# Attention and two gated layers on one core: the mask table written by GpSimd, and the first streamed pair turned ahead of the first gate

## The chip, the cores and the metric

The kernel runs on one core of a Trainium2 chip. The metric is the time of one execution on the device in microseconds (us), lower is better. Engines are named as the profile has them: PE (TensorE matmuls), PEld (its weight loads), ACT (ScalarE), DVE (VectorE), POOL (GpSimd) and SP (SyncE, which here only issues DMAs).

## The reference

Inputs are q, k and v of shape 4 x 8 x 576 x 64, in float32. Two attentions are added. One is local: a query sees only keys fewer than 4 positions away. The other works on q, k and v averaged over groups of 4 positions, and each of its rows is repeated 4 times. The result is laid out as 2304 tokens of 512 features and goes through two layers.

```python
mask = np.abs(pos[:, None] - pos[None, :]) < factor          # factor = 4
scores = np.where(mask, scale * q @ k.T, -1e9)
out_local = softmax(scores) @ v
out_up = np.repeat(softmax(scale * q_d @ k_d.T) @ v_d, factor, axis=2)
x = (out_up + out_local)                                      # 2304 x 512
h = x @ w_in;  x = (h * np.clip(h + 3, 0, 6) / 6) @ w_out     # 512 -> 2048 -> 512
h = max(x @ w1, x @ w2, x @ w3);  out = h @ w_out             # 512 -> 768 -> 512
```

## The kernel before, in words

The work is written out by hand: every engine has its own list of instructions in a fixed order, and semaphores order the engines among each other. An engine that waits holds up all that stands behind in its list.

Attention is done for 16 pairs of heads, n = 0 to 15. Pairs 0 to 3 (batch 0, `PAIRS` = 4) are done first, in an opening that is scheduled by hand: they share the work tiles a, b, c and again a. The other twelve are "streamed": their steps are spread over the slots of the first layer (two slots for each of its steps s), at the offsets in `STAGES`, by the function `attend` of each engine. Pair 4 starts at slot 0, and its offsets 1, 2, 3 and later fall into the first few steps.

For pairs 0 to 3, PE transposes q and k into PSUM (`turn_q`, `turn_k`), ACT copies them to SBUF (`copy_q`, `copy_k`), DVE sums groups of 4 columns (`pool_q`, `pool_k`), PE makes the local scores (`scores_local`) on top of a mask in bfloat16 (`maskb`, added by matmul), DVE takes the row maximum and subtracts it, ACT exponentiates, DVE inverts the sums, POOL multiplies by them (`norm_local`, `norm_down`) and adds groups of v (`sum_v`), PE transposes the weights and multiplies with v, and DVE adds up the result (`put_x`, which makes `x`).

For pairs 4 to 15, q and k are loaded in blocks of 32 and DVE transposes them itself (`turn_q` L1566, `turn_k` L1574), and DVE adds a float32 mask, `mask`, to the scores (`mask_local` L1588). `mask` is used from pair 4 on only. It is built from `bands`, three columns of band patterns that POOL writes first (affine selects, L744 to L755) and that lie inside the tile `lp_c`, which pair 2 writes for the first time in `sub_masked(2)`. Before, ACT copies `bands` to `mask` with one instruction for the whole table (L1411) and four small ones for the ends of the sequence (L1416, the list `ENDS`). These five stand between the last DMA that ACT issues, `load_k(2)`, and its first copy, `copy_q(0)`. DVE builds `maskb` from the same `bands` (L1804, L1810).

Every float32 product is made of three matmuls of rounded halves (`three`, L891 to L893): ACT writes the high half (`split_high`, `gate_high`, `high_w1`), DVE or POOL the low one (`split_low` L1679, `gate_low` L1719 on DVE; `low_w1` L798 on POOL). In the first layer step s has PE's `hidden(s)`, ACT's `gate_relu(s)` (L1337), DVE's `gate(s)` (L1712), ACT's `gate_high(s)`, DVE's `gate_low(s)`, and PE's `add_out(s)`. In `add_out(0)` the second output block uses the PSUM bank of `hidden(1)`, so PE waits there for `gate(1)`.

SP loads q and k of pair 4 (`load_qv(PAIRS)`, `load_kb(PAIRS)`) during the opening, in a fixed order with the weights of the first layer.

Of the kernel before, what the change touches and what calls it, by code (L numbers as in the profile page):

```python
# [7 lines left out]
ACT = mybir.ActivationFunctionType  # L8
# [5 lines left out]
P = 128  # L14
# [47 lines left out]
def attention_moe_kernel(  # L62
# [18 lines left out]
    PAIRS = H // 2  # L81
# [8 lines left out]
    KW = 64  # L90
    QW = 58
    NT = 10
    TPH = NT // 2
# [12 lines left out]
    def at_tile(h, i):  # L106
# [8 lines left out]
    ENDS = [(h, x, t, 1 + i // (NT - 1)) for h in range(2) for i in (0, NT - 1) for x in range(2) for t in range(TPH)  # L115
            if tile_of(h, x, t) == i]
# [134 lines left out]
    mask = work("mask", [P, 2, TPH, KW])  # L251
# [4 lines left out]
    with ExitStack() as ctx:  # L256
# [62 lines left out]
        bands = work_c.lp[:, 0, 0:3]  # L319
# [83 lines left out]
        s_mask = sem("s_mask")  # L403
        s_bands = sem("s_bands")
# [323 lines left out]
        def _(pool):  # L728
            g = nc.gpsimd
# [15 lines left out]
            for i in range(2):  # L745
                rows = bands[i * KW:(i + 1) * KW]
# [5 lines left out]
            for i, base, way in ((1, -HALO, 1), (2, S - 1 + HALO - QW * (NT - 1), -1)):  # L752
                mine = g.affine_select(out=bands[:, i], in_=bands[:, i], compare_op=ALU.is_ge, fill=NEG_RAW, base=base,
                                       pattern=[[way, KW]], channel_multiplier=0)
                mine.then_inc(s_bands, 1)  # L755

            def sum_v(n):
                to, t = land(n), tiles(n)

                pool.wait_ge(to.s_v4, 32 * turn_of(n))  # L760
                g.tensor_tensor(to.v4[:, :, :, 0:2, :].rearrange("r t h j d -> r (t h) (j d)"),
                                to.v4[:, :, :, 0:2, :].rearrange("r t h j d -> r (t h) (j d)"),
                                to.v4[:, :, :, 2:4, :].rearrange("r t h j d -> r (t h) (j d)"),
                                ALU.add).then_inc(s_vpart, 1)
                pool.wait_ge(s_vpart, n + 1)
                if before(n) >= 0:

                    pool.wait_ge(s_pvd, before(n) + 1)
                g.tensor_tensor(t.vd[:].rearrange("r t (h d) -> r (t h) d", h=2),
                                to.v4[:, :, :, 0, :].rearrange("r t h d -> r (t h) d"),  # L770
                                to.v4[:, :, :, 1, :].rearrange("r t h d -> r (t h) d"),
                                ALU.add).then_inc(s_vd, 1)
# [459 lines left out]
        def _(act):  # L1232
            fn = nc.scalar.activation
# [163 lines left out]
            def load_k(n):  # L1397
# [8 lines left out]
            fn(warm[:], half[:], ACT.Exp)  # L1406
            load_k(1)
            load_k(2)

            act.wait_ge(s_bands, 2)  # L1410
            fn(mask[:].rearrange("p h t w -> p (h t) w"), bands[:, 0].unsqueeze(1).to_broadcast([P, 2 * TPH, KW]),  # L1411
               ACT.Copy).then_inc(s_mask, 1)
            act.wait_ge(s_mask, 1)
            for head, side, at, end_of in ENDS:
                rows = slice(side * KW, (side + 1) * KW)
                fn(mask[rows, head, at], bands[rows, end_of], ACT.Copy).then_inc(s_mask, 1)  # L1416
            act.wait_ge(s_zero, 1)
            copy_q(0)
            copy_k(0)
# [116 lines left out]
        def _(dve):  # L1536
            vec = nc.vector

            def pool_q(n):
                t = tiles(n)  # L1540

                if n < PAIRS:
                    dve.wait_ge(s_cqk, 4 * n + 2)
                else:
                    dve.wait_ge(s_turn, 2 * (n - PAIRS) + 1)
                vec.tensor_reduce(t.qd[:], t.qT[:, 0:S].rearrange("p (n f) -> p n f", f=FACTOR),
                                  AX, ALU.add).then_inc(s_pool, 1)
# [11 lines left out]
            def turn_q(n):  # L1559

                to, t = land(n), tiles(n)

                dve.wait_ge(to.s_q, 32 + 64 * (n - PAIRS + 1))
                dve.wait_ge(s_sl, n)
                dve.wait_ge(s_pool, 2 * n)
                vec.transpose(t.qT[:, 0:S], q_blocks[:].rearrange("p n d -> p (n d)")).then_inc(s_turn, 1)  # L1566

            def turn_k(n):
                to, t = land(n), tiles(n)

                dve.wait_ge(to.s_k, 32 + 64 * (n - PAIRS + 1))
                dve.wait_ge(s_sl, n)
                dve.wait_ge(s_pool, 2 * n)
                vec.transpose(t.kT[:, HALO:HALO + S], k_blocks[:].rearrange("p n d -> p (n d)")).then_inc(s_turn, 1)  # L1574
# [42 lines left out]
            def sub_masked(n):  # L1617
                t = tiles(n)

                dve.wait_ge(s_lmax, n + 1)  # L1620
                for h, src in enumerate((t.ba, t.bb)):
                    mine = vec.tensor_tensor(
                        t.lp[:, h], src[:, 0:TPH * KW].rearrange("p (t w) -> p t w", w=KW),
                        t.lnm[:, h * TPH:(h + 1) * TPH].unsqueeze(2).to_broadcast([P, TPH, KW]), ALU.add)
                mine.then_inc(s_lsub, 1)
# [49 lines left out]
            def split_low(c, b, p):  # L1675
                lo, hi, at = part(c, b)

                dve.wait_ge(s_xh, SPLIT_NO[(c, b, p)])
                vec.tensor_tensor(xs1[c % 2][:, 1, p, at:at + hi - lo], x[:, p, lo:hi],  # L1679
                                  xs1[c % 2][:, 0, p, at:at + hi - lo].bitcast(F32), ALU.subtract).then_inc(s_xl, 1)  # L1680

            def attend(slot):
                early, late = splits_of(slot)
                for one in early:
                    split_low(*one)
                for n, i in at_slot(slot):
                    if i == STAGES[0]:
                        turn_k(n)
                        pool_q(n)
                        pool_k(n)  # L1690
                    if i == 4 and n + 1 < NP:
                        turn_q(n + 1)
                    if i == STAGES[1]:
                        mask_local(n)
                        max_local(n)
                        sub_local(n)
                    if i == STAGES[2]:
                        max_down(n)
                        scale_max(n)
                        inverse_local(n)  # L1700
                    if i == STAGES[2] + 1:
                        inverse_down(n)
                    if i == STAGES[4]:
                        put_x(n)
                for one in late:
                    split_low(*one)

            def gate(s):
                n = N1[s // F1]

                dve.wait_ge(s_relu, s + 1)
                vec.scalar_tensor_tensor(out=gated(s), in0=gated(s), scalar=1.0, in1=hidden_bank(s)[:, 0:n],  # L1712
                                         op0=ALU.min, op1=ALU.mult).then_inc(s_g, 1)

            def gate_low(s):
                n = N1[s // F1]

                dve.wait_ge(s_gh, s + 1)
                vec.tensor_tensor(gs[:, s % 2, 1, 0:n], gated(s), gs[:, s % 2, 0, 0:n].bitcast(F32),  # L1719
                                  ALU.subtract).then_inc(s_gl, 1)  # L1720
# [87 lines left out]
            for head, side, at, end_of in ENDS:  # L1808
                rows = slice(head * KW, (head + 1) * KW)
# [35 lines left out]
            split_low(0, 0, 2)  # L1845
            put_x(3)
            split_low(0, 0, 3)
            gate(0)
            gate_low(0)
            turn_q(PAIRS)  # L1850
            for s in range(STEPS):
                c, f = divmod(s, F1)
                if s + 1 < STEPS:
# [156 lines left out]
```

## Time and profile before

| | |
|---|---|
| median of 3 runs | 769.44 us (769.42 to 769.51) |
| the profiled execution | 769.99 us, of which its span is 768.2 us |
| PE busy | 753.4 us, 98% of the span |
| DVE, ACT, POOL busy | 436.2, 287.1, 212.2 us |

The span is the time from the first to the last instruction that the profile shows. The opening is the stretch up to about 45 us, in which only pairs 0 to 3 and the first matmuls of the first layer run. Lines of a timeline give the start in us, the duration in us, the engine, the line of the kernel, the operation, and what it writes and reads; "[0.35 <-DMA ...]" is the time that the engine sat idle before the instruction and what ended it. Durations include a tail that overlaps the next instruction of the same engine. Buffer names lose their numbers: `w` and `xs` stand for `w1` and `xs1`, `lp_c` also for `bands`, which lies in it.

### The profile page before, as it was taken

To read this page: it belongs to the slowest core of one execution; us is meant where nothing else is said; L and a number is where in the kernel's file an instruction comes from. 1 tells how busy PE (TensorE), PEld (TensorE's weight loads), DVE (VectorE), ACT (ScalarE), POOL (GpSimd) and SP (SyncE) were. 2 spreads that over 40 slices of the span, in tenths; PEclk is the share of its full clock that TensorE was granted. 3 is DMA by queue.
4 is the path that set the end of the run, shared out by engine and by line. 5 is a ranking of instruction groups with operands and counts; after the bars stand their busy time and mean duration, and the time that the engine had idled before them with its cause. 6 is when DMAs were issued, how large, how long until landed. Compare 5 with 4: busy or idle time off the path is not lost.

```text
span 768.2 us, 13345 instructions
## 1 busy us (share of the span) xinstructions
PE 753.4 (98%) x5238; PEld 667.9 (87%) x5238; DVE 436.2 (57%) x828; ACT 287.1 (37%) x627; POOL 212.2 (28%) x269
## 2 busy tenths in 40 slices
PE   7899999999999999999999999999999999999998
PEld 5667878878787778878999999999989999899996
DVE  6778566466546654663446746266671655535650
ACT  5745555343333334333435435223241222412211
POOL 4957765322022112201157640022200111011110
PEclk9999999999999999999999999999999999999999
DMA  9986533222321430201437885787014750137202
GB/s 191 193 235 152 105 59 64 49 80 55 65 39 26 119 64 21 46 19 55 178 129 281 323 317 188 283 318 280 6 41 141 271 192 1 56 127 282 98 4 80
DMA packets 123851, 100.48 MB, mean 131 GB/s; under 512 B 89996, under 2 KB 108428, under 8 KB 123788
## 3 DMA queue, kind: packets, MB, share of 16 engines
q1 hardware_dynamic: 120236, 98.75, 42.4%
q10 hardware_dynamic: 3552, 0.89, 0.7%
q8 instruction: 41, 0.67, 0.4%
q14 instruction: 22, 0.18, 0.1%
HBM read 73.66 MB, written 25.95 MB: 130 GB/s over the span
## 4 chain that ended last, share of the span: by engine, by line
PE 87%; DVE 4%; POOL 4%; ACT 2%; DMA 2%; issue 1%; ACTq 0%; SPq 0%; POOLq 0%; DVEq 0%
PE bank L891 28%; PE bank L892 27%; PE bank L893 27%; DMA t_scratch<-pl 2%; PE bank L1031 1%; PE bank L1008 1%; PE bank L953 1%; PE bank L997 1%; PE bank L983 1%; PE bank L970 1%; POOL pl L854 1%; POOL dp_a L790 1%; POOL w L798 1%; ACTq L1401 0%; DVE rg L1712 0%
## 5 line engine op out<-in xcount | busy, mean ns | idle before, releaser
L893 PE MATMUL bank<-xo,wt 128*128 128x384 f32 x378 | 126.3, 334 | 0.0
L891 PE MATMUL bank<-xo,wt 128*128 128x384 f32 x378 | 126.3, 334 | 0.0
L892 PE MATMUL bank<-xo,wt 128*128 128x384 f32 x378 | 126.3, 334 | 0.0
L891 PE MATMUL bank<-xs,w 128*128 128x512 f32 (+1 forms) x320 | 120.7, 377 | 1.6 <-POOL w L798 0.7
L891 PE MATMUL bank<-gs,w 128*128 128x512 f32 (+1 forms) x320 | 120.3, 376 | 0.9 <-DVE y L1726 0.5
L1712 DVE SCALAR_TENSOR_TENSOR rg<-rg,bank 128x512 f32<-128x512 f32 (+1 forms) x80 | 50.6, 633 | 122.4 <-ACT rg L1337 122.0
L893 PE MATMUL bank<-xs,w 128*128 128x512 f32 (+1 forms) x320 | 117.8, 368 | 0.0
L892 PE MATMUL bank<-gs,w 128*128 128x512 f32 (+1 forms) x320 | 117.7, 368 | 0.0
L892 PE MATMUL bank<-xs,w 128*128 128x512 f32 (+1 forms) x320 | 117.7, 368 | 0.0
L893 PE MATMUL bank<-gs,w 128*128 128x512 f32 (+1 forms) x320 | 117.6, 368 | 0.0
L1337 ACT ACTIVATE rg<-bank,half 128x512 f32<-128x512 f32 (+1 forms) x80 | 51.6, 644 | 150.1 <-PE bank L893 150.0
L1719 DVE TENSOR_TENSOR gs<-rg,gs 128x512 fp32r<-128x512 f32 (+1 forms) x80 | 62.3, 779 | 33.0 <-ACT gs L1343 32.8
L891 PEld LDWEIGHTS bank<-xo,wt 128*128 128x128 f32 x378 | 70.9, 188 | 0.1
L892 PEld LDWEIGHTS bank<-xo,wt 128*128 128x128 f32 x378 | 70.9, 188 | 0.1
L893 PEld LDWEIGHTS bank<-xo,wt 128*128 128x128 f32 x378 | 70.9, 188 | 0.0
L891 PEld LDWEIGHTS bank<-xs,w 128*128 128x128 f32 x320 | 60.1, 188 | 11.3 <-issue 1.7
L891 PEld LDWEIGHTS bank<-gs,w 128*128 128x128 f32 x320 | 60.0, 188 | 11.1 <-issue 2.3
L893 PEld LDWEIGHTS bank<-xs,w 128*128 128x128 f32 x320 | 60.1, 188 | 7.8
L893 PEld LDWEIGHTS bank<-gs,w 128*128 128x128 f32 x320 | 60.1, 188 | 7.8
L892 PEld LDWEIGHTS bank<-xs,w 128*128 128x128 f32 x320 | 60.1, 188 | 6.7
L892 PEld LDWEIGHTS bank<-gs,w 128*128 128x128 f32 x320 | 60.1, 188 | 6.6
L1343 ACT ACTIVATE gs<-rg 128x512 fp32r<-128x512 f32 (+1 forms) x80 | 47.0, 588 | 46.3 <-DVE rg L1712 46.3
(252 smaller groups left out, 1124.4 us busy)
## 6 DMA issues: line engine op xcount, KB each, us to landing
wt<-t_scratch SPq DMA_DIRECT2D x19, 1792.0 KB, 7.7
t_scratch<-ph SPq DMA_DIRECT2D x9, 896.0 KB, 3.6
t_scratch<-pl SPq DMA_DIRECT2D x9, 896.0 KB, 5.9
b_raw<-in_moe_w_dram SPq DMA_DIRECT2D x9, 512.0 KB, 4.0
xr<-x_scratch SPq DMA_DIRECT2D x3, 1536.0 KB, 11.0
out_dram<-o_sb SPq DMA_DIRECT2D x18, 256.0 KB, 2.0
w_raw<-in_moe_w_in_dram SPq DMA_DIRECT2D x16, 256.0 KB, 4.0
w_raw<-in_moe_w_out_dram SPq DMA_DIRECT2D x16, 256.0 KB, 5.6
```

Of the source, the lines that this page charges most:

```text
L790: mine = g.tensor_tensor(dp[:, a:b], dp[:, a:b], t.dinv[:, a:b].unsqueeze(2).to_broadcast([DT, b - a, SD]), ALU.mult)
L798: mine = g.tensor_tensor(w1[:, f, 1, 2 * i:2 * i + 2], w1_raw[f][:, 2 * i:2 * i + 2], w1[:, f, 0, 2 * i:2 * i + 2].bitcast(F32), ALU.subtract)
L854: g.tensor_tensor(low[:, o], pl_sum[b % 2][:, o], high[:, o].bitcast(F32), ALU.subtract).then_inc(s_tl2, 1)
L891: mm(dst, w[0], m[0], start=start, stop=False, skip_group_check=True)
L892: mm(dst, w[0], m[1], start=False, stop=False, skip_group_check=True)
L893: return mm(dst, w[1], m[0], start=False, stop=stop, skip_group_check=True)
L953: mine = mm(dst[x * KW:(x + 1) * KW, i * KW:(i + 1) * KW], t.qT[rows, a:a + KW], t.kT[rows, a:a + KW], start=n >= PAIRS, stop=True, skip_g ...
L970: mine = mm(dst[0:DT, i * SD:(i + 1) * SD], t.qd[rows, i * DT:(i + 1) * DT], t.kd[rows, :], start=True, stop=True)
L1337: fn(gated(s), hidden_bank(s)[:, 0:n], ACT.Relu, bias=half[:, 0:1], scale=1.0 / 6.0).then_inc(s_relu, 1)
L1343: fn(gs[:, s % 2, 0, 0:n], gated(s), ACT.Copy).then_inc(s_gh, 1)
L1712: vec.scalar_tensor_tensor(out=gated(s), in0=gated(s), scalar=1.0, in1=hidden_bank(s)[:, 0:n], op0=ALU.min, op1=ALU.mult).then_inc(s_g, 1)
L1719: vec.tensor_tensor(gs[:, s % 2, 1, 0:n], gated(s), gs[:, s % 2, 0, 0:n].bitcast(F32), ALU.subtract).then_inc(s_gl, 1)
```

## The change

POOL copies `bands` to `mask`, right after it has made `bands`, and waits after each of the five copies; ACT's five instructions go. DVE waits for the last copy before `sub_masked(2)` overwrites `lp_c`. On DVE, `turn_q(PAIRS)` moves from behind `gate_low(0)` to ahead of `gate(0)`; `turn_k(PAIRS)` moves from behind `gate(1)` to the same place; `pool_q(PAIRS)` moves from behind `gate(1)` to between `gate(0)` and `gate_low(0)`. `pool_k(PAIRS)` stays.

```diff
@@ POOL, behind the affine selects that make bands
+            pool.wait_ge(s_bands, 2)
+            g.tensor_copy(mask[:].rearrange("p h t w -> p (h t) w"),
+                          bands[:, 0].unsqueeze(1).to_broadcast([P, 2 * TPH, KW])).then_inc(s_mask, 1)
+            for no, (head, side, at, end_of) in enumerate(ENDS):
+                rows = slice(side * KW, (side + 1) * KW)
+                pool.wait_ge(s_mask, no + 1)
+                g.tensor_copy(mask[rows, head, at], bands[rows, end_of]).then_inc(s_mask, 1)
+            pool.wait_ge(s_mask, 1 + len(ENDS))
@@ ACT, behind load_k(2)
-            act.wait_ge(s_bands, 2)
-            fn(mask[:].rearrange("p h t w -> p (h t) w"), bands[:, 0].unsqueeze(1).to_broadcast([P, 2 * TPH, KW]),
-               ACT.Copy).then_inc(s_mask, 1)
-            act.wait_ge(s_mask, 1)
-            for head, side, at, end_of in ENDS:
-                rows = slice(side * KW, (side + 1) * KW)
-                fn(mask[rows, head, at], bands[rows, end_of], ACT.Copy).then_inc(s_mask, 1)
             act.wait_ge(s_zero, 1)
             copy_q(0)
@@ DVE, sub_masked
                 dve.wait_ge(s_lmax, n + 1)
+                if n == 2:
+
+                    dve.wait_ge(s_mask, 1 + len(ENDS))
@@ DVE, attend
                     if i == STAGES[0]:
-                        turn_k(n)
-                        pool_q(n)
+                        if n > PAIRS:
+                            turn_k(n)
+                            pool_q(n)
                         pool_k(n)
@@ DVE, end of the opening
             put_x(3)
             split_low(0, 0, 3)
+            turn_q(PAIRS)
+            turn_k(PAIRS)
             gate(0)
+            pool_q(PAIRS)
             gate_low(0)
-            turn_q(PAIRS)
```

## Rows read from the trace of the kernel before

**Rows 1.** Windows: stretch, its us, busy PE, PEld, DVE, ACT, POOL, clock, DMA, GB/s

```profile
65.00:768.20 703.20, 699.14 (x4541) 626.80 (x4540) 389.65 (x704) 246.72 (x515) 171.14 (x208) 1.00 0.39 124
```

**Rows 2.** Chain that ended last, 5 to 8 us: start us, us, what

```profile
5.54 0.75 ACT mask L1411
...
7.42 0.57 ACT qT_a L1239
```

**Rows 3.** Timeline, PE and PEld in the opening

```profile
5.65 0.60 PE L910 MATMUL bank<-ident,q_nat_a 96*128 96x96 f32 x5 [0.85 <-DMA q_nat_a<-in_q_dram]
...
12.60 0.36 PEld L920 LDWEIGHTS bank<-ident,k_nat_c 96*128 96x128 f32 x4 [0.35 <-DMA k_nat_c<-in_k_dram]
...
13.43 0.75 PE L953 MATMUL bank<-kT_b,qT_b 64*64 64x64 f32 x40
```

**Rows 4.** Timeline, DVE in the opening

```profile
4.80 0.62 DVE L1810 TENSOR_SCALAR maskb<-lp_c 64x64 bf16<-64x64 f32 x4
...
14.69 0.88 DVE L1612 TENSOR_REDUCE lnm_b<-bank 128x5 f32<-128x320 f32 x2
...
18.37 0.22 DVE L1646 RECIPROCAL linv_b<-leps_b 128x10 f32<-128x10 f32 x1
```

**Rows 5.** Timeline, POOL in the opening

```profile
3.80 0.43 POOL L753 TENSOR_SCALAR_AFFINE_SELECT lp_c<-lp_c 128x64 f32<-128x64 f32 x2
14.18 1.40 POOL L780 TENSOR_TENSOR lp_a<-lp_a,linv_a 128x320 f32<-128x320 f32 x2 [9.95 <-DVE linv_a L1646]
15.55 1.26 POOL L761 TENSOR_TENSOR v_a<-v_a 72x512 f32<-72x512 f32 x1
...
18.83 1.40 POOL L780 TENSOR_TENSOR lp_b<-lp_b,linv_b 128x320 f32<-128x320 f32 x2
...
22.43 1.29 POOL L790 TENSOR_TENSOR dp_b<-dp_b,dinv_b 72x288 f32<-72x288 f32 x2 [0.17 <-DVE dinv_b L1654]
```

**Rows 6.** Instructions on the tile k_blocks up to 55 us, and issue to landing

```profile
L550 SPq DMA_DIRECT2D k_blocks<-in_k_dram x4: 372/497/795, 34.4 to 36.2; - x4
...
DMA to landing us min/median/max: 3.8/3.8/3.8
```

**Rows 7.** Timeline, DVE around the first gates

```profile
43.13 1.21 DVE L1679 TENSOR_TENSOR xs<-x,xs 128x512 fp32r<-128x512 f32 x1 [0.70 <-ACT xs L1307]
46.17 0.69 DVE L1712 SCALAR_TENSOR_TENSOR rg<-rg,bank 128x512 f32<-128x512 f32 x1 [1.84 <-ACT rg L1337]
47.56 0.69 DVE L1719 TENSOR_TENSOR gs<-rg,gs 128x512 fp32r<-128x512 f32 x1 [0.70 <-ACT gs L1343]
48.17 0.77 DVE L1566 STREAM_TRANSPOSE qT_a<-q_blocks 128x576 f32<-128x576 f32 x1
...
53.09 0.88 DVE L1588 TENSOR_TENSOR lp_a<-bank,mask 128x320 f32<-128x320 f32 x2
...
63.40 5.31 DVE L1719 TENSOR_TENSOR gs<-rg,gs 128x512 fp32r<-128x512 f32 x1
```

**Rows 8.** Timeline, ACT and PE around the first gates

```profile
47.52 0.69 ACT L1337 ACTIVATE rg<-bank,half 128x512 f32<-128x512 f32 x1
...
48.88 0.40 PE L893 MATMUL bank<-gs,w 128*128 128x512 f32 x1
49.57 0.50 PE L891 MATMUL bank<-gs,w 128*128 128x512 f32 x1 [0.29 <-DVE rg L1712]
...
51.84 0.81 PE L953 MATMUL bank<-kT_a,qT_a 64*64 64x64 f32 x40
...
64.74 0.50 PE L891 MATMUL bank<-xs,w 128*128 128x512 f32 x1 [0.68 <-POOL w L798]
```

**Rows 9.** Timeline, POOL around the first gates

```profile
46.25 0.74 POOL L769 TENSOR_TENSOR vd_a<-v_a 72x256 f32<-72x256 f32 x1
51.20 3.28 POOL L798 TENSOR_TENSOR w<-w_raw,w 128x256 fp32r<-128x256 f32 x4 [4.21 <-ACT w L1312]
...
63.27 6.03 POOL L798 TENSOR_TENSOR w<-w_raw,w 128x256 fp32r<-128x256 f32 x8
```

## The prediction, made before the changed kernel ran

> **What bounds the kernel now.** I first read the windows, to see where PE is not busy. From 65 us to the end PE is busy for 699.14 of 703.20 us [rows 1]: that part is PE's own work, and whatever the change brings there, it brings by letting it begin earlier. So only the first 65 us count, and a microsecond won ahead of 65 us moves the end by a microsecond, as long as nothing that arrives at a fixed time (a DMA) takes it back.
>
> Then I read the chain of work that ended last, for that stretch. It goes through ACT's five mask copies (5.54 to 7.40 us) into `copy_q(0)` at 7.42 [rows 2], through DVE to POOL's first product at 14.18, and from there mostly along POOL, whose instructions stand almost back to back up to 22 us [rows 5], and on to the end of the opening. After that it goes through the last split of x (DVE, 43.13) and the first gate (46.17) [rows 7], and then along DVE to POOL's low halves of the weights and to PE at 64.74, which had sat idle for 0.68 us [rows 8]. Both edits touch this chain. The timelines then say how much of each is really free.
>
> **Part 1: ACT without the mask copies.** ACT would next wait for PE's transposed queries. PE turns them from 5.65 to 6.25 [rows 3], and `copy_q(0)` starts right behind, at about 6.28 in place of 7.42: 1.14 us earlier. The copies of k and DVE's work for pair 0 follow at the same distance, and POOL's first product moves from 14.18 to 13.04. POOL had been idle for 9.95 us there [rows 5], so it takes the work at once.
>
> Not all of this survives, because the loads don't move. PE waits for the keys of pair 2 until 12.60 [rows 3], and the scores of pair 1 stand behind them in PE's list. They still end at 13.43 + 0.75 = 14.18 us [rows 3]. DVE took their maximum at 14.69, because it was late itself [rows 4]; it can now do it at 14.20, 0.49 us earlier. So the inverse sums of pair 1, ready at 18.37 + 0.22 = 18.59 [rows 4], come at 18.10. POOL, 1.14 us early, has to wait for them: its product for pair 1 starts at 18.17 in place of 18.83 [rows 5], 0.66 us earlier. At 22.43 POOL had waited 0.17 us for the second inverse of pair 1 [rows 5]. That one comes down from POOL's first products through PE and ACT, so it moves by nearly the full 1.14 us, and the wait goes too: 0.66 + 0.17 = 0.83 us. Behind it POOL stays the bound, and everything in the opening moves by 0.83 us.
>
> What the copies cost on POOL: the trace has no copy there. Below, five copies are no more than the work of POOL's selects: the last two, of 64 columns each, took 0.43 us, so 640 columns take at most 10 x 0.215 = 2.15 us and a corner 0.22 us. The nearest row by size, 640 columns with two inputs, took 1.40 us [rows 5]; a copy has one input, and I take 1.0 us (between 0.7, half of that row, and 2.15). With four corners at 0.22 to 0.5 us, their waits included, POOL is done between 5.9 and 8.4 us. Its next work comes at 13.04: 4.6 us of cover at the least, so I cost it at nothing. DVE's new wait ahead of `sub_masked(2)` (about 20 us) is long fulfilled, also nothing.
>
> The copies could hold DVE's `maskb`, which is written in the same microsecond (its four corners take 0.62 us from 4.80) [rows 4] and must be there when PE makes the first scores, past 6.28 + 0.57 = 6.85 us. Without any hold it ends at 5.42. If the corners wait for POOL's large copy alone, it ends at 4.3 + 1.0 + 0.62 = 5.9, and with 2.15 us at 7.1. I take no cost; the upper bound, every corner of one engine behind one of the other up to about 8.5 us, takes back the whole of part 1. The Trainium skill (SBUF — State Buffer, Who interferes with whom) says that a VectorE `tensor_scalar` that reads with both ports and a GpSimd instruction lock each other out for a whole instruction. By that page the corners wait for one large copy at the most; this trace has no POOL instruction beside them.
>
> **Part 2: the transposes ahead of the first gate.** Times here are those of the trace before, ahead of the shift by 0.83.
>
> DVE ends `split_low(0, 0, 3)` at 44.34 and is idle for 1.84 us until the first gate at 46.17 [rows 7]. Two transposes of 0.77 us take 1.54 us, so they fit and leave 0.3 us. They need the keys of pair 4 at about 43.5 real time; the last of the four DMAs was issued at 36.2 and they land in 3.8 us, so by 40.0 [rows 6]. If that were 3.5 us later it would cost the difference. `pool_q(4)` reads as many columns as a transpose, so I give it 0.77 us at the most; it falls into the 0.70 us in which DVE waited for `gate_high(0)` ahead of 47.56 [rows 7]: nothing to 0.07, and I take nothing.
>
> What it frees: `gate(1)` had stood behind `turn_q(4)` (48.17, until 48.86) [rows 7]. ACT had finished its input at 47.52 + 0.69 = 48.21 [rows 8]; so the gate, 0.69 us long like the one at 46.17 [rows 7], ends near 48.92, not 49.5. PE had waited for it in `add_out(0)`: its matmul started at 49.57, 0.69 us behind the one before at 48.88; from it to the scores of pair 4 at 51.84 there are nine matmuls, 0.25 us apart [rows 8]. PE wins 0.69 - 0.25 = 0.44 us. The scores of pair 4 end at 51.84 + 0.81 - 0.44 = 52.21 [rows 8].
>
> DVE had come late to them: with `turn_k`, `pool_q` and `pool_k` of pair 4 ahead of `gate_low(1)`, it began `mask_local(4)` only at 53.09 [rows 7]. Without two of the three it waits for PE, and begins at 52.24: 0.85 us earlier. All that follows is one line of work without slack: maximum, subtraction, `gate(2)`, `gate_high(2)`, the exponentials, the inverse, POOL's `norm_down(4)`, POOL's `low_w1(4)` from 63.27 [rows 9], and PE at 64.74, which wants its first two pieces. PE reaches that point 0.44 us or more earlier and had 0.68 us of idle time there [rows 8], so it can follow POOL all the way: 0.85 us.
>
> **Sum.** 0.83 + 0.85 = 1.68 us. The profiled execution took 769.99 us (span 768.2), 0.55 more than the median 769.44. A saving in waits should be the same in both: 769.44 - 1.68 = 767.8 us, and a span of about 766.5. A measurement of this kernel can tell about 0.2%, 1.5 us, from no change; the forecast lies just beyond.
>
> **The rivals.**
>
> *Late v.* POOL's sum over v of pair 0, now wanted at 14.41, starts at 15.55 before [rows 5] without a wait; all that the trace proves is that v had landed by then. The keys of pair 2 landed just ahead of 12.60 [rows 3], and v is next in the queue. If it lands at 15.5, POOL is back in its old place and only the 0.17 us go: 0.17 + 0.85 = 1.02, 768.4 us. Against it: that would be 3 us behind the keys, for two DMAs of the same size. 8%.
>
> *The mask copies collide.* `maskb` is ready only at 8.3 us and part 1 gives nothing: 769.44 - 0.85 = 768.6 us. For it: DVE's `gate_low(3)` took 5.31 us beside eight POOL instructions [rows 7, 9]. Against it: POOL waits between its corner copies, which lets DVE in. 10%.
>
> *A hold gives part 2 back.* `split_low(1, 0, 1)` of DVE, ahead of `mask_local(4)`, now meets the start of POOL's four weight halves (3.28 us, from 51.20 [rows 9], in the new order from about 50.6) with no `gate_low(1)` ahead of it. If it is held like `gate_low(3)`, to the end of that run at 53.9, the mask starts at 54.1, 1.0 us later than before: 0.83 - 1.0 = -0.2, 769.6 us. 12%.
>
> *Slower than before.* The same hold strikes `split_low(0, 0, 3)`, at 43.13 (1.21 us) [rows 7], beside a run of POOL that lasts, weight halves and sums over v together, until 46.25 + 0.74 = 46.99 [rows 9]. PE's `hidden(0)` waits for it. Held until POOL stops, it ends 2.65 us later: 2.65 - 1.68 = 0.97 us slower, 770.4 us. It decides from a hold of 1.7 us on. Against it: all engines around it move by the same 0.83 us, so they meet as before. 4%. The Trainium skill (the same section) has a VectorE instruction with two SBUF inputs wait for the one GpSimd instruction that started first. By that page the most would be one sum over v, not a run; but the 5.31 us of `gate_low(3)` are seven of POOL's instructions long [rows 7, 9], so the trace goes beyond it.
>
> **How the numbers follow.** The forecast has 63%, the four rivals 34%, and 3% are for what I don't see. Its own range is 1.2 to 2.2 us (part 1 from 0.6 to 1.1, part 2 from 0.44, PE's own share, to 1.1), 767.2 to 768.2. With late v and the collision it is 81%, and their cases reach to 768.6; with 0.2 us of margin on that side the range is 767.1 to 768.8 us. Faster by over 0.2% (below 767.9) is three quarters of the forecast's case, 0.48. Slower by over 0.2% needs 3.2 us of new waits, 0.03, which holds mishaps that I have not named. The rest, 0.49, is within 0.2%.
>
> **What the profile after would show.** `copy_q(0)` at 6.28; the scores of pair 1 still at 13.4; POOL's first product at 13.0, that of pair 1 at 18.2, `norm_down(1)` at 21.6 without a wait. The first gate near 45.3 with the two transposes ahead of it and some 0.3 us idle between; no wait of PE inside `add_out(0)`; `mask_local(4)` at 51.4; PE's matmul of 64.74 at 63.0. Wrong would be: POOL's copies past 13 us, the corner writes of `maskb` past 7 us, a transpose that waits for a DMA, or an instruction of DVE with two inputs in SBUF that takes over 2 us ahead of 60 us.

## The result, and the profile after

The changed kernel took 768.63 us (median of 20 executions, 766.94 to 770.92), the kernel before 771.19 us (20 executions, 769.17 to 772.38). The ratio is 0.997 with an interval of 0.9962 to 0.9977: faster by 0.30%, with the whole interval past the 0.2% that was to count as a change. The time lies inside the range of 767.1 to 768.8, 0.8 us above the forecast of 767.8. But the kernel before took 1.75 us more than in the three executions that the forecast started from, and the difference between the kernels is 2.3 us by the ratio (0.003 x 771.19) and 2.6 us between the plain medians, where the sum said 1.68.

The profiled execution of the changed kernel is 769.70 us (span 767.9 us), not one of its typical ones. The windows show why (stretch, its us, busy us of PE, PEld, DVE, ACT, POOL, granted clock, DMA share, GB/s):

```profile
10.00:12.00 2.00, 0.96 (x8) 0.71 (x7) 2.00 (x5) 1.47 (x4) 0.00 (x0) 0.88 1.23 201
12.00:14.00 2.00, 2.00 (x14) 1.48 (x13) 1.44 (x5) 0.57 (x1) 0.90 (x2) 0.50 1.34 180
14.00:16.00 2.00, 2.00 (x52) 1.74 (x54) 0.26 (x1) 1.74 (x9) 1.92 (x3) 0.50 1.06 218
16.00:18.00 2.00, 2.00 (x52) 1.67 (x45) 1.84 (x5) 0.59 (x5) 0.53 (x1) 0.50 1.17 198
18.00:20.00 2.00, 2.00 (x20) 1.43 (x19) 1.92 (x6) 0.68 (x1) 1.28 (x2) 0.91 0.97 236
65.00:768.00 703.00, 699.08 (x4541) 627.09 (x4541) 390.76 (x704) 247.11 (x517) 171.56 (x209) 1.00 0.39 124
```

From about 11.5 to 18.3 us PE runs at 0.50, the lower of its two levels (1.2 of 2.4 GHz). In the timeline of the opening (start, duration, instruction, idle time before and its releaser) two things are to be seen: what the change did, and what the clock took.

```profile
4.29 1.04 POOL L759 COPY mask<-lp_c 128x640 f32<-128x640 f32 x1
5.38 1.11 POOL L764 COPY mask<-lp_c 64x64 f32<-64x64 f32 x4
4.79 1.02 DVE L1816 TENSOR_SCALAR maskb<-lp_c 64x64 bf16<-64x64 f32 x4
6.27 0.57 ACT L1249 ACTIVATE qT_a<-bank 128x480 f32<-128x480 f32 x1 [2.96 <-PE bank L920]
11.23 0.83 PE L920 MATMUL bank<-ident,q_nat_c 96*128 96x96 f32 x5 [1.04 <-DMA q_nat_c<-in_q_dram]
13.10 1.40 POOL L790 TENSOR_TENSOR lp_a<-lp_a,linv_a 128x320 f32<-128x320 f32 x2 [6.60 <-DVE linv_a L1651]
14.74 1.28 PE L963 MATMUL bank<-kT_b,qT_b 64*64 64x64 f32 x40
20.08 1.40 POOL L790 TENSOR_TENSOR lp_b<-lp_b,linv_b 128x320 f32<-128x320 f32 x2 [0.54 <-DVE linv_b L1651]
23.88 1.29 POOL L800 TENSOR_TENSOR dp_b<-dp_b,dinv_b 72x288 f32<-72x288 f32 x2 [0.37 <-DVE dinv_b L1659]
```

`copy_q(0)` starts at 6.27 and POOL's first product at 13.10, as forecast. Then PE, which had waited 1.04 us for the queries of pair 2, makes the 40 scores of pair 1 in 1.28 us instead of 0.75 [rows 3], and POOL gets pair 1 at 20.08, where 18.17 was forecast and 18.83 was before [rows 5].

Around the first gates everything is therefore late in this trace, but the order is the forecast one:

```profile
44.55 1.21 DVE L1684 TENSOR_TENSOR xs<-x,xs 128x512 fp32r<-128x512 f32 x1 [0.70 <-ACT xs L1317]
45.68 0.77 DVE L1568 STREAM_TRANSPOSE qT_a<-q_blocks 128x576 f32<-128x576 f32 x1
46.38 0.73 DVE L1576 STREAM_TRANSPOSE kT_a<-k_blocks 128x576 f32<-128x576 f32 x1
47.59 0.69 DVE L1718 SCALAR_TENSOR_TENSOR rg<-rg,bank 128x512 f32<-128x512 f32 x1 [0.48 <-ACT rg L1347]
52.10 0.72 DVE L1684 TENSOR_TENSOR xs<-x,xs 128x64 fp32r<-128x64 f32 x1 [0.39 <-ACT xs L1317]
53.56 0.89 DVE L1590 TENSOR_TENSOR lp_a<-bank,mask 128x320 f32<-128x320 f32 x2 [0.74 <-PE bank L963]
65.20 0.50 PE L901 MATMUL bank<-xs,w 128*128 128x512 f32 x1 [0.67 <-POOL w L808]
```

From the first gate to `mask_local(4)` it is now 53.56 - 47.59 = 5.97 us, and it was 53.09 - 46.17 = 6.92 [rows 7]: part 2 gives 0.95 us, and DVE waits for PE there, where it had come late itself. The last row starts 0.46 us later than in the trace before [rows 8], and yet the span is 0.3 us shorter: what follows it took 767.9 - 65.20 = 702.7 us and 768.2 - 64.74 = 703.5 before. That stretch has two lengths in the traces whose clock stays at 1.00 there: 702.7 to 702.8 us in eight, 703.3 to 703.5 in four, of both the old kernel and the new. The four (the kernel before, `p2_turns_early`, `a_repeat` and `f_fill_same_count`) share one wait. ACT waits 3.8 to 3.9 us for a DMA near 445 us, 2.3 to 3.2 in the other eight; DVE's next gate is late by it, and PE waits 0.3 to 0.4 us for that gate. From the trace of the kernel before:

```profile
446.77 0.63 ACT L1358 ACTIVATE ph<-b_raw 128x512 fp32r<-128x512 f32 x1 [3.85 <-DMA t_scratch<-pl]
448.82 0.44 PE L891 MATMUL bank<-xs,w 128*128 128x384 f32 x1 [0.43 <-DVE rg L1712]
```

So the landing of one DMA moves the end by about 0.6 us in a stretch that the prediction took for PE's own work. No experiment here touches it.

So this trace shows part 2 whole and part 1 buried under a clock drop. It does not show where 2.3 us come from. Three questions are left: what each part is worth by itself, whether the drop belongs to the change, and why the kernel before took 771.2 us and not 769.4.

### The profile page after: what moved, and what is told of

Its sections match the earlier page's. It is cut to its first block, busy times and chain, and to the rows that moved or that the text cites. A ratio compares the mean times of both kernels' runs of the same rounds, so it can differ in the third digit from the quotient of the medians.

```text
span 767.9 us, 13347 instructions
## 1 busy us (share of the span) xinstructions
PE 756.0 (98%) x5238; PEld 670.5 (87%) x5238; DVE 437.4 (57%) x828; ACT 285.0 (37%) x622; POOL 213.6 (28%) x274
## 4 chain that ended last, share of the span: by engine, by line
PE 92%; DVE 3%; POOL 2%; ACT 1%; DMA 1%; issue 0%; SPq 0%; DVEq 0%; POOLq 0%
PE bank L901 29%; PE bank L903 28%; PE bank L902 28%; PE bank L1041 1%; PE bank L963 1%; PE bank L1018 1%; DMA q_nat_c<-in_q_dram 1%; PE bank L980 1%; PE bank L993 1%; PE bank L1007 1%; POOL w L808 1%; POOL dp_a L800 0%; DVE gs L1725 0%; SPq L527 0%; DVE lp_a L1590 0%
```

## The experiments

Twelve runs were made, in three groups; the kernels of a group and the kernel before shared a chip. An execution counts here as one with a clock drop when its mean granted clock is below 0.999.

**Each part alone, the change again, and PE kept busy.** The theory was that the parts are worth what the waits say; the rival, that a clock drop in PE's idle time decides.

`p1_mask_on_gpsimd` has the POOL, ACT and `sub_masked` part of the diff and leaves DVE's order as before:

```diff
 (POOL) +g.tensor_copy(mask, ...)   +g.tensor_copy(mask corner, ...) x4
 (ACT)  -fn(mask, ...)              -fn(mask corner, ...) x4
```

> Part 1 alone (mask written by GpSimd, transposes where they were). The sum of the prediction: 0.8 us faster than before in executions without a drop of the granted clock, 0.1% (ratio about 0.999); copy_q(0) near 6.3 us, GpSimd's first product near 13.1, PE waits for the queries of pair 2 near 11.2 us. Rival (the opening is bound by the loads and by TensorE's clock): no gain or a loss, because PE now idles about 1 us for the queries of pair 2 and its granted clock falls in some executions; then the runs spread over 2 us and more, and those with a clock below 1.000 are the slow ones.

Measured: 770.03 us (768.81 to 771.13, 12 executions) against 771.08 us (23 executions), ratio 0.9985 (0.9976 to 0.9995). The timeline of its profiled execution:

```profile
18.52 0.33 PE L993 MATMUL bank<-ident,lp_a 128*128 128x128 f32 x1 [0.89 <-issue]
22.16 1.29 POOL L800 TENSOR_TENSOR dp_b<-dp_b,dinv_b 72x288 f32<-72x288 f32 x2 [0.53 <-DVE dinv_b L1659]
45.86 0.69 DVE L1717 SCALAR_TENSOR_TENSOR rg<-rg,bank 128x512 f32<-128x512 f32 x1 [1.83 <-ACT rg L1347]
64.42 0.50 PE L901 MATMUL bank<-xs,w 128*128 128x512 f32 x1 [0.68 <-POOL w L808]
65.53 0.63 PE L901 MATMUL bank<-xs,w 128*128 128x512 f32 x1
```

The first gate is only 0.31 us earlier than before, because PE stopped for 0.89 us inside `turn_local(0)` with nothing in the profile to wait for ("issue"). And here the clock fell just ahead of 65 us: matmuls of 512 columns take 0.63 us instead of 0.39. In the executions without a drop part 1 alone is worth 0.3 us (769.40 in 6, against 769.72 in 7 of the kernel before), where 0.8 was expected; that is what the trace with the stop shows too.

`p2_turns_early` is the other half:

```diff
             split_low(0, 0, 3)
+            turn_q(PAIRS)
+            turn_k(PAIRS)
             gate(0)
+            pool_q(PAIRS)
             gate_low(0)
-            turn_q(PAIRS)
```

> Part 2 alone (transposes and pool_q ahead of the gates, mask still written by ScalarE). The sum of the prediction: 0.85 us faster than before, ratio 0.999, from mask_local(4) 0.85 us nearer to the first gate; the opening up to the first gate as before (46.2 us in an execution like the one profiled before). Rival: 0.44 us only, PE's own wait in add_out(0), if the line to GpSimd's low halves gives nothing; or all of the 2.3 us measured for the whole change, if part 1 brings nothing.

Measured: 769.86 us (768.4 to 771.1, 12 executions), ratio 0.9987 (0.9975 to 0.9999). Its opening is that of the kernel before, but in its profiled execution the clock fell between 8.5 and 9 us, right behind PE's wait for `copy_k(0)`. First two rows of its windows, then its timeline:

```profile
8.00:10.00 2.00, 1.57 (x46) 1.46 (x47) 1.49 (x3) 0.37 (x2) 0.00 (x0) 0.69 1.35 217
10.00:12.00 2.00, 2.00 (x14) 1.85 (x13) 1.73 (x5) 1.02 (x3) 0.00 (x0) 0.50 1.23 203
```

```profile
8.43 0.33 PE L946 MATMUL bank<-maskb,identb 64*64 64x320 bf16 x4 [1.65 <-ACT kT_a L1251]
46.56 0.69 DVE L1714 SCALAR_TENSOR_TENSOR rg<-rg,bank 128x512 f32<-128x512 f32 x1 [0.49 <-ACT rg L1338]
64.21 0.50 PE L892 MATMUL bank<-xs,w 128*128 128x512 f32 x1 [0.68 <-POOL w L799]
```

From the first gate to the second hidden product it is 17.65 us, against 64.74 - 46.17 = 18.57 before [rows 7, 8]: 0.92 us. In the 4 executions without a drop it is worth 1.2 us (768.52 against 769.72). Both single parts still had drops often, in 6 and 8 of their 12 executions; the kernel before had them in 16 of 23 on that chip.

`a_repeat` is the changed kernel again, without any edit.

> The changed kernel once more, as the yardstick for the other runs of this call: 1.7 us faster than before by the sum of the prediction, 2.3 us by the measured ratio 0.997. If the surplus of 0.6 us comes from executions of the kernel before that are disturbed, the runs of before spread from 769.2 to 772.4 again, while the fastest of each kernel stand 1.7 to 2.2 us apart.

Measured: 768.16 us (767.53 to 769.38, 6 executions), ratio 0.9964 (0.995 to 0.9978). Its profiled execution has the clock at 1.00 all through, but it has PE's stop:

```profile
18.37 0.33 PE L993 MATMUL bank<-ident,lp_a 128*128 128x128 f32 x1 [1.15 <-issue]
22.02 1.29 POOL L800 TENSOR_TENSOR dp_b<-dp_b,dinv_b 72x288 f32<-72x288 f32 x2 [0.80 <-DVE dinv_b L1659]
45.74 0.69 DVE L1718 SCALAR_TENSOR_TENSOR rg<-rg,bank 128x512 f32<-128x512 f32 x1 [0.49 <-ACT rg L1347]
63.39 0.50 PE L901 MATMUL bank<-xs,w 128*128 128x512 f32 x1 [0.68 <-POOL w L808]
```

So the drop in the trace above does not come with every execution of the change (1 of these 6 had one, 6 of the 20 above): between these two executions of one kernel it makes 47.59 - 45.74 = 1.85 us at the first gate, although the second has the stop.

`w_warm_pe` is the changed kernel with idle matmuls in PE's two early gaps:

```diff
+            keep_warm(4)
             scores_local(0)
...
+            keep_warm(6)
             turn_q(2)
```

> The changed kernel with 4 idle matmuls ahead of scores_local(0) and 6 ahead of turn_q(2), where PE waited 0.8 and 1.0 us. If the granted clock fell at 11 us because PE idled there, it now stays at 1.000 in all runs, none is above 768.9 us, and the median is about 767.8 (0.8 below the changed kernel's 768.63). If the drop has nothing to do with PE's idle time, the clocks below 1.000 and the spread stay as they were, and the idle matmuls cost 0 to 0.3 us.

Measured: 767.38 us (766.88 to 768.02, 5 executions, none with a drop), ratio 0.9953 (0.9939 to 0.9968). First gate at 44.73, POOL without a wait at `norm_down(1)` (21.01), and no stop in `turn_local(0)`. Ten matmuls of no use bring 0.8 us over `a_repeat` (0.5 over its five executions without a drop); but they close gaps and also shift PE's later instructions by ten places in its program, so the next group had to part the two.

**What the idle matmuls do.** `f_shift_only` adds ten tiny ones where PE has time and leaves the gaps open:

```diff
             keep_warm(20)
+            for _ in range(10):
+                mm(STEP0[:, 0:8], idle[:, 0:P], idle[:, 0:8], start=True, stop=True, skip_group_check=True)
```

> The changed kernel with 10 matmuls of 8 columns behind the first 20 idle ones, where PE waits for q anyway: they fill no later gap and move all later PE instructions 10 matmuls back in the program. If PE's stall of 1.15 us between the fourth and fifth transpose of turn_local(0), seen in two of three traces with part 1, is a late piece of PE's own program (a boundary that lies there), it is gone or lies elsewhere, GpSimd waits less than 0.3 us ahead of norm_down(1), and the executions at a clock of 1.000 are about 0.8 us faster than the changed kernel's: median near 767.9. Executions with a lower clock stay about as frequent as before (a quarter). If the stall has another cause (the bank, a semaphore), it stays, and the time is that of the changed kernel, 768.6.

Measured: 767.41 us (767.11 to 767.73, 6 executions, no drop), ratio 0.9969 (0.9957 to 0.998); no stop, first gate at 45.58. With the gap of 0.78 us ahead of the scores of pair 0 left open it is no slower than `w_warm_pe`, and none of the six executions has a drop, where a quarter was expected. So filling is not the only way to this time.

`f_fill_same_count` fills the gaps and takes ten idle matmuls away behind them, so that all later instructions stand where they stood:

```diff
+            keep_warm(4)
             scores_local(0)
...
+            keep_warm(6)
             turn_q(2)
...
-            keep_warm(8)
...
-            keep_warm(4)
+            keep_warm(2)
```

> The changed kernel with the two gaps filled (4 and 6 idle matmuls) but 10 idle matmuls taken away later, 8 behind scores_local(2) and 2 of 4 behind scores_down(1), so that turn_local(0) stands at the same place in PE's program. If the stall is a program boundary, it is back: about 1 us of idle time at the fifth transpose of turn_local(0), and the time at a clock of 1.000 is that of the changed kernel at 1.000, about 768.2. If the filled gaps are what removed the stall, there is none and the median is near 767.4. The new gap of 1.2 us at 14.3 us may let the clock fall in some executions.

Measured: 767.71 us (767.5 to 768.36, 9 executions, no drop), ratio 0.9967 (0.9957 to 0.9977); no stop here either, first gate at 44.86, with a new gap of PE of 1.18 us at 15.44 that brought no drop. If the place in the program made the stop, the two kernels had to differ, and they did not: the place does not explain the stop, as far as single traces can say.

`f_before_filled` is the kernel before with its early gap filled:

```diff
+            keep_warm(12)
             scores_local(0)
```

> The kernel before with 12 idle matmuls ahead of scores_local(0), where PE idled 1.93 us. 17 of 23 executions of the kernel before in the last call had a granted clock below 1.000, up to 2.6 us slower. If that gap is what lets the clock fall, now few or none are below 1.000, the median is about 769.7 (1.4 us under the 771.1 of before) and the ratio 0.998, so that about 1 us of the 2.6 us between the kernels is the clock and 1.7 us the moved work. If the clock falls for another reason, ratio 1.000 and the same share of low clocks.

Measured: 769.06 us (768.72 to 770.42, 11 executions, no drop) against 770.28 us for the kernel before on that chip (20 executions, 11 with a drop), ratio 0.9986 (0.9976 to 0.9996). Twelve matmuls whose result nobody reads make the old kernel 1.2 us faster, in this gap:

```profile
8.79 0.33 PE L945 MATMUL bank<-maskb,identb 64*64 64x320 bf16 x4 [1.93 <-ACT kT_a L1250]
```

The first gate is at 46.13, nearly where it was (46.17 [rows 7]): nothing on the way to the gate became faster; PE still sits idle for 0.55 of the 1.93 us. The drops that went are 0.8 of the 1.2 us: the 9 executions of the kernel before without one had a median of 769.49. The other 0.4 us are not explained; the profiled executions differ by the late DMA near 445 us, which this one does not have.

`f_best_filled` adds to `w_warm_pe` idle matmuls in two later gaps of PE:

```diff
+                        if n == PAIRS:
+                            keep_warm(4, tiles(n).bb)      # between turn_local(4) and turn_down(4)
...
+                if s == 4:
+                    pe.wait_ge(s_g, s)
+                    keep_warm(4, bank[HB])                 # ahead of hidden(4)
```

> The changed kernel with the two gaps of the opening filled, as in the run with 767.38, and with 4 idle matmuls between turn_local(4) and turn_down(4) and 4 ahead of hidden(4), where PE idles 0.7 and 0.7 us before the stretch from 65 us on (in one trace of part 1 the granted clock fell right there and cost 1.3 us). If such falls are part of the spread, all executions are at 1.000 and the median is 767.0 to 767.4, no execution above 768.0; if not, the same as without, 767.4. 0.2 us slower if an idle matmul delays the real ones.

Measured: 767.07 us (767.0 to 767.38, 5 executions, no drop), ratio 0.9966 (0.9953 to 0.9978). It has the lowest median and the narrowest range; by the ratio to the kernel before on its own chip `w_warm_pe` (0.9953) is no slower. In its timeline PE's idle time ahead of the second hidden product is 0.24 us, no longer 0.68, but the product starts where it does in `f_fill_same_count` (62.52), because POOL's halves of the weights set it:

```profile
62.50 0.50 PE L901 MATMUL bank<-xs,w 128*128 128x512 f32 x1 [0.24 <-POOL w L808]
```

**The two parts without the drops.** By now two filled kernels said 46.13 - 44.86 = 1.27 us for part 1, where 0.83 was forecast. Four kernels on one chip were to decide it, all with their early gaps filled: neither part, each alone, both. `g_before_filled` and `g_turns_filled` have `keep_warm(12)` ahead of `scores_local(0)`; `g_mask_filled` and `g_both_filled` have the 4 and 6 of `w_warm_pe`, since without ACT's copies the first gap is smaller. So the filling changes together with part 1; part 2 is compared under the same filling each time.

```diff
 g_before_filled:  kernel before   + keep_warm(12)
 g_mask_filled:    part 1 alone    + keep_warm(4), keep_warm(6)
 g_turns_filled:   part 2 alone    + keep_warm(12)
 g_both_filled:    changed kernel  + keep_warm(4), keep_warm(6)
```

> The kernel before with twelve idle matmuls ahead of the scores of pair 0, again, as the base of a set of four in which PE does not sit idle for more than about a microsecond early in the opening. If the clock drops of the kernel before come from that early gap, every execution is at a granted clock of 0.999 or more and the median is near 769.1 us, as in the run before this one. If the earlier result was chance, a third or more of the executions are below 0.999 and the median is above 769.8 us.

> The mask on GpSimd alone, with four and six idle matmuls in the two early gaps. Theory: without PE's stall and without clock drops this part is worth 1.27 us, as the first gates of the two filled kernels said (46.13 against 44.86): first gate near 44.9, median near 767.8 us. Rival: the part is worth the forecast 0.83 us and the rest was the loads' scatter: first gate near 45.3, median near 768.2 us. Second rival, the clock drops at 65 us that the same part showed without filling belong to the part itself: executions below 0.999 come back and the median is above 768.8 us.

> The early transposes alone, with twelve idle matmuls ahead of the scores of pair 0. Theory: 0.92 to 0.96 us, whatever else is done: first gate near 46.5 (later than before, since the transposes stand ahead of it), PE's first matmul of the second hidden product near 63.8, median near 768.1 us, no execution below 0.999. Rival: the part pays only beside the other one; then the median stays near 769.1 us.

> Both parts with four and six idle matmuls, the version that took 767.38 us, again, on the same chip as its three halves. Theory: the two parts add up, 1.27 + 0.94 = 2.2 us below the filled kernel before, near 766.9 us if that takes 769.1. Rival: they overlap, and the sum of the two single gains is larger than the gain of both by 0.5 us or more.

Measured, with the kernel before at 771.02 us on this chip (18 executions, 13 with a drop):

| kernel | median us | range, executions | with a drop | ratio to the kernel before | below `g_before_filled` |
|---|---|---|---|---|---|
| `g_before_filled` | 769.22 | 768.84 to 770.70, 12 | 2 | 0.9981 (0.9972 to 0.999) | |
| `g_mask_filled` | 768.57 | 767.85 to 768.78, 6 | 0 | 0.9969 (0.9958 to 0.998) | 0.65 |
| `g_turns_filled` | 768.13 | 767.83 to 768.58, 6 | 0 | 0.9966 (0.9954 to 0.9978) | 1.09 |
| `g_both_filled` | 767.49 | 767.20 to 767.66, 5 | 0 | 0.9956 (0.9944 to 0.9968) | 1.73 |

The parts add up: 0.65 + 1.09 = 1.74 against 1.73 us. The 1.27 us did not come back. The theory of a larger part 1 fell, and the smaller of the two values, the rival in that expectation, stands. Two of the 12 executions of `g_before_filled` have a drop, where none was expected; without them its median is 769.12, and the three gains are 0.55, 0.98 and 1.63 us. The timelines agree; `g_before_filled` first:

```profile
7.25 0.57 ACT L1240 ACTIVATE qT_a<-bank 128x480 f32<-128x480 f32 x1
22.27 1.29 POOL L790 TENSOR_TENSOR dp_b<-dp_b,dinv_b 72x288 f32<-72x288 f32 x2 [0.17 <-DVE dinv_b L1655]
45.99 0.69 DVE L1713 SCALAR_TENSOR_TENSOR rg<-rg,bank 128x512 f32<-128x512 f32 x1 [1.84 <-ACT rg L1338]
64.56 0.50 PE L891 MATMUL bank<-xs,w 128*128 128x512 f32 x1 [0.68 <-POOL w L798]
```

`g_mask_filled`, the same places:

```profile
6.54 0.57 ACT L1251 ACTIVATE qT_a<-bank 128x480 f32<-128x480 f32 x1 [3.23 <-PE bank L920]
21.62 1.29 POOL L800 TENSOR_TENSOR dp_b<-dp_b,dinv_b 72x288 f32<-72x288 f32 x2 [0.17 <-DVE dinv_b L1661]
45.35 0.69 DVE L1719 SCALAR_TENSOR_TENSOR rg<-rg,bank 128x512 f32<-128x512 f32 x1 [1.84 <-ACT rg L1349]
63.91 0.50 PE L901 MATMUL bank<-xs,w 128*128 128x512 f32 x1 [0.68 <-POOL w L808]
```

`g_turns_filled`:

```profile
6.97 0.57 ACT L1241 ACTIVATE qT_a<-bank 128x480 f32<-128x480 f32 x1
21.98 1.29 POOL L791 TENSOR_TENSOR dp_b<-dp_b,dinv_b 72x288 f32<-72x288 f32 x2 [0.18 <-DVE dinv_b L1656]
45.71 0.69 DVE L1715 SCALAR_TENSOR_TENSOR rg<-rg,bank 128x512 f32<-128x512 f32 x1 [0.50 <-ACT rg L1339]
63.35 0.50 PE L892 MATMUL bank<-xs,w 128*128 128x512 f32 x1 [0.68 <-POOL w L799]
```

`g_both_filled`:

```profile
6.32 0.57 ACT L1251 ACTIVATE qT_a<-bank 128x480 f32<-128x480 f32 x1 [3.01 <-PE bank L920]
21.39 1.29 POOL L800 TENSOR_TENSOR dp_b<-dp_b,dinv_b 72x288 f32<-72x288 f32 x2
45.11 0.69 DVE L1720 SCALAR_TENSOR_TENSOR rg<-rg,bank 128x512 f32<-128x512 f32 x1 [0.49 <-ACT rg L1349]
51.09 0.89 DVE L1592 TENSOR_TENSOR lp_a<-bank,mask 128x320 f32<-128x320 f32 x2 [0.72 <-PE bank L963]
62.74 0.50 PE L901 MATMUL bank<-xs,w 128*128 128x512 f32 x1 [0.68 <-POOL w L808]
```

Read down the columns. Part 1 moves `norm_down(1)` from 22.27 to 21.62 alone and to 21.39 with part 2, and the first gate by 0.64 and 0.88 us. Part 2 changes nothing in the opening, and yet `norm_down(1)` is 0.29 us earlier in `g_turns_filled`: that is scatter of the opening. It lies ahead of `copy_q(0)`, the first row of each: from there to the first gate it is 38.74, 38.81, 38.74 and 38.79 us. The same kernel shows the scatter too: the first gate is at 44.73 in `w_warm_pe` and at 45.11 in `g_both_filled`, at 46.13 in `f_before_filled` and at 45.99 in `g_before_filled`. No pair of single traces gives part 1 better than that, and the 1.27 us were such a pair. From the gate to the second hidden product it is 18.57, 18.56, 17.64 and 17.63 us: part 2 is 0.93 us, in both pairs of traces.

What happens between `copy_q(0)` and the first gate hardly varies. In the four traces without part 1 and without a drop there it is 38.74 or 38.75 us; in the six with part 1, without a drop and without PE's stop, it is 38.79 to 38.83. So part 1 brings to the gate what it brings to `copy_q(0)`, less under 0.1 us. That start lies at 6.97 to 7.42 us in the five traces without part 1 and at 5.93 to 6.75 in the nine with it, 0.9 us apart on average; with part 1 ACT waits there for PE's first turned queries.

The two longest executions of `g_before_filled` (770.67 and 770.70 us) are the two with a drop. The profiled one is the first of them, and its windows put the drop behind PE's 0.73 and 0.68 us ahead of the second hidden product, where `g_mask_filled` kept 1.00 behind 0.71 and 0.68 us:

```profile
65.00:70.00 5.00, 5.00 (x36) 3.58 (x38) 3.58 (x2) 1.17 (x4) 5.00 (x7) 0.66 0.00 0
```

## Where the prediction held, and the steps that failed

**The chain and the mask.** Held. `copy_q(0)` 6.27 (forecast 6.28), POOL's first product 13.10 (13.04). POOL's large copy took 1.04 us (1.0), the corners 1.11, and POOL was done at 6.49, inside the bounds of 5.9 to 8.4. The `maskb` corners took 1.02 us beside them instead of 0.62 [rows 4], done at 5.81, ahead of their use at 7.64. The rival of the colliding copies is out.

**Part 1, 0.83 us.** Near in size, and not for the reason given: 0.65 us by the medians, 0.64 and 0.60 us at the first gate (45.99 to 45.35 without part 2, 45.71 to 45.11 with it). The step that failed is "Not all of this survives, because the loads don't move", by which 0.31 of the 1.14 us were to be lost at the keys of pair 2. They held nothing: in the traces of part 1 whose clock stayed at 1.00 there, PE waited for those keys in one only, 0.19 us, and the scores of pair 1, forecast at 13.4, began at 12.66 to 13.05. Less than 0.1 us is lost between `copy_q(0)` and the first gate. What is smaller than forecast is the gain ahead of it: `copy_q(0)` moves by 0.9 us on average, and by 0.71 and 0.65 in the four kernels above, not by 1.14. That the two errors nearly cancel is luck. The wait of 0.17 us at `norm_down(1)`, a term of the sum, is still there in `g_mask_filled` and gone in `g_both_filled`.

Not foreseen at all is PE's stop inside `turn_local(0)` (0.89 and 1.15 us), which left 0.31 and 0.43 us of part 1 at the first gate in the traces of `p1_mask_on_gpsimd` and `a_repeat`. Late v is out as a rival: POOL's sum over v of pair 0 followed its product without a wait (14.46 behind 13.10).

**Part 2, 0.85 us.** Right, and a little low: 0.92 to 0.95 us in the traces, 1.09 by the medians. (The low ends of the two parts, 0.6 and 0.44, add up to 1.04, where the prediction has 1.2 as the low end of its own range.) The two transposes found their data and fitted (0.48 us idle behind them, 0.3 forecast), PE had no wait inside `add_out(0)`, and `mask_local(4)` waited for PE. The hold that the third rival feared is there and costs nothing: `split_low(1, 0, 1)`, a piece of 64 columns that took 0.22 us elsewhere in that trace, took 0.72 us at 52.10, at the start of POOL's weight halves. But it had taken 0.75 us before too, and DVE still waited 0.74 us for PE behind it. `split_low(0, 0, 3)` took 1.21 us as before, so the slower case is out too.

**The sum and its base: the step that failed.** The sum of 1.68 us is what the undisturbed kernels show: 1.73 us with the gaps filled, and 1.5 to 1.8 us between the executions without a drop (1.7 between the medians of all of them). These are 21 of the kernel before in the three groups (769.61; by group 769.72, 769.49 and 769.64), 14 of the changed one in the result above (768.08) and 5 of `a_repeat` (767.90), which shared the chip of the 769.72. But the step "A saving in waits should be the same in both: 769.44 - 1.68" took the three executions shown as the kernel's time, and PE's idle time in the opening as worth only its length. Those three, 769.42 to 769.51, were like executions without a drop. Of the 61 of the kernel before in the three groups 40 had one, and took 769.92 to 772.63 us. Of the changed kernel 7 of 26 had one. The missing term is what the drops add to a median. Over all 61 executions of the kernel before it is 770.92 - 769.61 = 1.3 us, over the 26 of the changed kernel 768.45 - 767.93 = 0.5 us. So some 0.8 us of the difference are the drops that the change spares, more or less from chip to chip, and the rest are the waits. With it the effect lies clear of the 0.2%, and the largest chance, 0.49 on a difference within 0.2%, stood on the wrong side. What failed for the difference is the base and a term that was left out; part 2's waits were right, and part 1's hold at the loads was not.

**What stays open.** Why the changed kernel has fewer drops is shown only in part. With the gap of 1.93 us filled, 21 of 23 executions had none, so that gap matters. But part 1 alone, which shortens it to 0.78 us, still had drops in 6 of 12, and part 2 alone, which leaves it at 1.65, in 8 of 12; `f_shift_only` left 0.78 us open and had none in 6. Six executions do not settle it. So the length of that gap alone is not the whole cause. Filling also brings more than the drops: without them the kernel before has 769.49 and 769.64 us on the two chips, and filled 769.06 and 769.12, some 0.5 us less. What these are is not known. Also open is PE's stop, though something goes with it. The first packet of one instruction queue (q8) ran between 15 and 16 us in the two traces with the stop, and ahead of 15 us in the twelve others; `a_repeat` in the stretch from 15 to 16 us (queue and kind, packets, MB, share):

```profile
q8 instruction: 1, 0.02, 7.7%
```

Whether it carries PE's program, and whether its being late makes the stop some 2 us later, no run shows; nor is it known why the packet was late.

## What to carry to other kernels

When two parts of an edit remove waits on the same chain, their sum from the trace can come within 0.1 us and still not be the difference that a median shows: ask how many executions the time before rests on, and whether the critical engine has idle gaps early, as here of 1.0 and 1.9 us. To measure an effect of 0.2%, first take the disturbance out of both kernels (a few idle matmuls in PE's gaps), then compare neither part, each alone, and both on one chip. Filling such gaps is worth trying for its own sake: here it gave more in the kernel before (1.2 to 1.8 us) than either part of the change. And before two single traces are compared, look for the point behind which they run alike, here `copy_q(0)`: what differs ahead of it is scatter or gain, and only many executions tell which.

## What the runs showed of the hardware that was not expected

- The granted clock fell to 0.50 for some 3 to 7 us in four traces: behind PE's idle 1.65 us ahead of 8.43, behind 1.04 us ahead of 11.23, and twice behind 0.7 us and 0.68 us ahead of 64.4 to 64.6. It did so in some executions of a kernel and not in others: 40 of 61, and 2 of 23 with the early gap filled. The Trainium skill (TensorE: Matmul & The Clock Gate, What's actually happening) says that the number of matmuls at the lower level at a kernel's start differs from run to run of one kernel. These drops come later, inside the kernel, and differ from run to run too. A matmul of 512 columns took 0.63 us instead of 0.39.
- DVE's four `maskb` corners took 1.02 us instead of 0.62 beside POOL's copies. The whole of it is in the first: 0.58 us from 4.79, until about the end of POOL's large copy (4.29 + 1.04 = 5.33), and 0.18 to 0.19 us for the others, as before. The Trainium skill (SBUF — State Buffer, Who interferes with whom) lets each engine lock the other out for a whole instruction; one corner that waits for one copy agrees with that.
- Two executions of one kernel, with the clock at 1.00 in both, differed by 0.38 us at the first gate (`w_warm_pe` and `g_both_filled`), all of it ahead of `copy_q(0)` (5.93 and 6.32), so a difference of that size in a pair of traces is no result.
